# One fused attention + MLP + routed-expert kernel: first chunk and main expert 304 tokens wide in place of 288

## The chip, the core and the metric

The kernel runs on one core of a Trainium2 chip. The metric is the device time of one execution in microseconds; lower is better. A profiler recorded one execution of the kernel before, and all rows below come from it.

## The reference, cut to what matters

```python
def reference(**kwargs):
    attn_out = _attn_ref(...)                 # 2 x 8 heads, 576 positions, 64 wide: local + memory part
    x = attn_out.transpose(0, 2, 1, 3).reshape(1152, 512)
    x = _moe_ref(x, w_in, w_out)              # 512 -> 2048 -> 512
    return _moe2_ref(x, w_gate, w1, w2, 288)  # 8 experts, 512 -> 1024 -> 512

# _moe_ref: h = x @ w_in; g = h where h >= 1, 0 where h <= -1, else (h + 1)**2 / 4; return g @ w_out
# _moe2_ref: each token goes to the expert with its largest logit (x @ w_gate). An expert
# takes its first 288 tokens in order; the others give rows of zeros.
# A kept token's row is gate * (relu(x @ w1[e]) @ w2[e]), gate its softmax share.
```

An expert's later tokens are dropped, so a row of the output is zero unless its token is among the first 288 of its expert.

## The kernel before, in words

The 1152 tokens are held feature-major, as `xT`. After the attention the first layer (`w_in`, 2048 wide) runs over four chunks of 288 tokens. The products of the first layer, of the first chunk's second layer (`first_result`) and of the main expert are made as three matmuls each, from a high and a low part of either factor (`hidden`, `first_result`, `main_first`, `main_second`). For each chunk PE makes 8 pairs of column tiles in turn (`d` = 0 to 7); VectorE clips (`clip`), ACT applies the bias and the square, VectorE adds (`add_terms`).

Only the first chunk is carried through `w_out` to the second layer's input `x2T`. The other chunks' tokens only need their expert's number, for which `w_out @ w_gate` is built once and applied (`logits`). The expert of token 0 is the main expert: all 288 tokens of the first chunk go through it, and `main_id` scatters those that chose it.

Between the matmuls of a chunk the routing runs: `token_logits`, `choose`, `positions`, `place`, `ranks`, `rank_tokens`. Every token that is kept by an expert and was not handled with the first chunk gets a rank on a list (`left`, `slot_l`). From all four chunks VectorE builds one-hot rows (`hot`), and PE makes the list of at most 32 tokens with 12 small matmuls at the end of the main expert's first layer (`list_tokens`). `name_jobs` names the main expert and up to two others.

The few listed tokens (`few_...`) are gathered by POOL from `x_d`, the attention's output that VectorE turned (`turn_x`) and SP stored (`store_rows`) through two buffers, `x_rows`. They go through the whole first layer again (`few_hidden`, then the products at line 2189), and through three experts (`few_first`, `few_second`): the main one, whose weights are in place, and two others, whose weights SP loads late, with the first layer's weights reloaded ahead of them. Should the list be too long or more experts be needed, all engines enter `work`, which runs whole experts (`jobs_of`).

The order of the work on each engine is written out by hand, one program for each; engines wait on semaphores. PE's order at the end is main expert, second layer of the few, the main expert's rows (`expert_rows`), three first and three second products of the few; VectorE scales the rows (`row_out`), POOL scatters them, and last it scatters the few tokens' pieces.

Of the kernel before, what the change touches and what calls it, by code (L numbers as in the profile page):

```python
# [4 lines left out]
F32 = mybir.dt.float32  # L5
F32R = mybir.dt.float32r
BF16 = mybir.dt.bfloat16
I32 = mybir.dt.int32
# [5 lines left out]
def build_program(nc, q, k, v, m_prev, z_prev, beta, w_in, w_out, w_gate, w1, w2, out, capacity):  # L14
# [33 lines left out]
    assert N % CHUNK == 0 and CHUNK <= 512  # L48
# [6 lines left out]
    with ctx:  # L55
# [32 lines left out]
        wout, _, _ = sb("wout", [P, FT, DM], F32)  # L88
# [7 lines left out]
        ones_f, _, _ = sb("ones_f", [1, P], F32)  # L96
# [10 lines left out]
        X_SIZE = 4 * KT * CHUNK  # L107
        x_hi = [sb(f"x_hi{n}", [P, KT, CHUNK], F32R)[0] for n in range(2)]
        x_lo = [sb(f"x_lo{n}", [P, KT, CHUNK], F32R)[0] for n in range(2)]
        assert X_SIZE % 32 == 0 and 4 * S <= X_SIZE and D == 64 and S % 32 == 0  # L110
# [9 lines left out]
        EARLY = (offset[0] - phase) // (8 * CHUNK) - 2  # L120
# [9 lines left out]
        tailmask, _, _ = sb("tailmask", [P, S], F32)  # L130
# [9 lines left out]
        z_rows, _, _ = sb("z_rows", [NPAIR, 2 * D], F32)  # L140
        gate_mem, _, _ = sb("gate_mem", [P, BH], F32)
# [8 lines left out]
        assert S == 2 * CHUNK and NR == slot_tiles  # L150
# [6 lines left out]
        sq = [sb(f"sq{n}", [P, 2, CHUNK], F32)[0] for n in range(2)]  # L157
        g_raw, g_at, _ = sb("g_raw", [P, FT, CHUNK], F32)
        lgT, _, _ = sb("lgT", [P, CHUNK], F32)
# [3 lines left out]
        reused = offset[0]  # L163
        GSLOTS = (reused - x_rows_at) // (4 * CHUNK)
        g_hi, _, _ = sb("g_hi", [P, GSLOTS, CHUNK], F32R, at=x_rows_at)
        g_lo, _, _ = sb("g_lo", [P, FT, CHUNK], F32R, at=g_at)
        x2T, x2T_at, _ = sb("x2T", [P, DT, CHUNK], F32)
        row, _, _ = sb("row", [ST, NCH, NR, ROW], F32)
        main_gate, _, _ = sb("main_gate", [ST, NR], F32)
        main_id, _, _ = sb("main_id", [ST, NR], I32)  # L170

        lg, _, _ = sb("lg", [ST, NR, E], F32)
        ex, _, _ = sb("ex", [ST, NR, E], F32)
        eq, _, _ = sb("eq", [ST, NR, E], F32)
        pick, _, _ = sb("pick", [ST, NR, E], F32)
# [6 lines left out]
        lseen, _, _ = sb("lseen", [ST, 1], BF16)  # L182
        lsum, _, _ = sb("lsum", [ST, 1], F32)
# [3 lines left out]
        assert NCH == 4 and 4 * NR * P + 4 * P <= 4 * DM  # L187
        hot = [sb(f"hot{n}", [ST, NR, P], BF16, at=(wg_rep_at, zero_at)[n // 2] + 2 * NR * P * (n % 2))[0] for n in range(NCH)]
        wg_pad, _, _ = sb("wg_pad", [P, KT, 32], F32, at=zero_at)
        few_iota, _, _ = sb("few_iota", [ST, P], F32, at=zero_at + 4 * NR * P)  # L190
        parts, _, _ = sb("parts", [ST, NTOK, PARTS], BF16)
# [3 lines left out]
        col_hot, _, _ = sb("col_hot", [E, E + 1], BF16)  # L195
        col_name, _, _ = sb("col_name", [E, P], BF16)
        scal, _, _ = sb("scal", [1, 4], F32)
        jobs, _, _ = sb("jobs", [1, 3, E + 1], I32)
# [5 lines left out]
        few_e, _, _ = sb("few_e", [P, OTHERS + 1], F32)  # L204
        few_eq, _, _ = sb("few_eq", [P, OTHERS + 1], F32)
        few_gate, _, _ = sb("few_gate", [P, OTHERS + 1], F32)
# [7 lines left out]
        y_few, _, _ = sb("y_few", [P, DM_PART], F32, at=zero_at)  # L214
# [7 lines left out]
        assert 4 * DT * F + 4 * ET * DM <= min(4 * KT * DFF, 4 * NPAIR * S + 16 * KT * CHUNK)  # L222
# [14 lines left out]
        x2_hi, _, _ = sb("x2_hi", [P, DT, CHUNK], F32R, at=x_rows_at)  # L237
        x2_lo, _, _ = sb("x2_lo", [P, DT, CHUNK], F32R, at=x2T_at)
        yT, _, _ = sb("yT", [P, DT, SLOTS], F32, at=x2T_at)

        offset[0] = phase
        h_hi, _, _ = sb("h_hi", [P, ET, SLOTS], F32R)
        h_lo, _, _ = sb("h_lo", [P, ET, SLOTS], F32R)
        later_at = offset[0]
        hT, _, _ = sb("hT", [P, ET, SLOTS], F32, at=phase)
        x_few, _, _ = sb("x_few", [P, DM_PART], F32)
        x_fewT, _, _ = sb("x_fewT", [P, KT, FEW], F32)
        g_few, _, _ = sb("g_few", [P, DM], F32)
# [114 lines left out]
        s_scal = sem("s_scal")  # L363
        s_job = sem("s_job")
# [30 lines left out]
        s_fh = sem("s_fh")  # L395
        s_fc = sem("s_fc")
        s_fre = sem("s_fre")
        s_fsq = sem("s_fsq")
        s_fg = sem("s_fg")
        s_fgte = sem("s_fgte")  # L400
        s_f2 = sem("s_f2")
        s_f2e = sem("s_f2e")
# [7 lines left out]
        s_tabj = sem("s_tabj")  # L410
        s_jid = sem("s_jid")
# [5 lines left out]
        x_d = nc.dram_tensor("x_d", [N, DM], F32, kind="Internal").ap()  # L417

# [43 lines left out]
        STATIC = 16 * slot_tiles  # L462

        def jobs_of(eng, work, first=None):

            eng.wait_ge(s_job, 2)
            number = eng.value_load(jobs[0:1, 2, 0:1], min_val=0, max_val=E)
# [9 lines left out]
        GATE = ("sum", "eps", "gate", "tok", "exp", "p0", "rest0", "p1", "rest1", "p2")  # L477
        PLACE = ("left", "over", "lsum", "slotf", "slot")
        END = ("slot_l", "lseen")
        FIRST = CHOOSE + ("first", "prod", "pos", "csum", "seen", "hot", "hprod", "handled") + PLACE + ("mtmp", "mid"  # L480
                          ) + GATE + ("mgate",) + END + ("base", "cols", "other", "done", "named", "listed")
        MIDDLE = ("prod", "pos", "csum", "seen", "bprod", "bsum", "pos2") + PLACE
        STEPS = (FIRST, CHOOSE + MIDDLE + GATE + END + ("listed",), CHOOSE + MIDDLE + GATE + END + ("listed",),
                 CHOOSE + GATE + MIDDLE + END + ("listed",))
# [4 lines left out]

        def turns_of(c):  # L490

            return ((), (0, 1), (2, 3, 4), (5, 6, 7))[c]
# [37 lines left out]
        def _(sp):  # L530
# [75 lines left out]
            def store_rows(j):  # L606

                sp.wait_ge(s_xre, j + 1)
                b, m = divmod(j, KT)
                for a in range(4):  # L610
                    sp.dma_start(x_d[b * S:(b + 1) * S, a * P + 32 * m:a * P + 32 * m + 32].rearrange("(g t) c -> t g c", t=32),
                                 x_rows[j % 2][32 * a:32 * a + 32, :].rearrange("t (g c) -> t g c", c=32)).then_inc(s_xst[j % 2], 16)

            for j in turns_of(1):
                store_rows(j)
# [5 lines left out]
            for j in range(turns_of(2)[0], NPAIR):  # L621
                store_rows(j)
# [7 lines left out]
            sp.wait_ge(s_fh, 1)  # L630
            first_weights(2, others[1])
            second_weights(2, others[1])

            def work(n):

                sp.wait_ge(s_kye, 1)
                sp.wait_ge(s_out, STATIC + 16 * slot_tiles * n)
                sp.wait_ge(s_scat, 16 * NTOK)
                e = sp.value_load(jobs[0:1, 0, bass.ds(n, 1)], min_val=0, max_val=E - 1)
                sp.dma_start(tab_job[:, :, :],  # L640
                             slots_d[bass.ds(e * SLOTS, SLOTS), :].rearrange("(r p) c -> p r c", p=ST)).then_inc(s_tabj, 16)
                sp.dma_start(win_raw[:, :, :], w_in.rearrange("(k p) f -> p k f", p=P)).then_inc(s_win, 16)
                first_weights(0, e)
                second_weights(0, e)
# [3 lines left out]
        def h_bank(d):  # L648

            return (bank_a, bank_b)[d % 2][:, :].rearrange("p (t c) -> p t c", t=2)[:, :, 0:CHUNK]  # L650
# [7 lines left out]
        row_banks = list(f_bank[0:3])  # L658
        list_ps = bank_o[:, 112:112 + PARTS]
        col_ps, cum_ps = bank_o[0:E, 120:122], bank_o[0:E, 122:123]  # L660
        names_ps, sum_ps = bank_o[:, 128:128 + E + 1], bank_o[0:1, 140:142]
# [15 lines left out]
        k_banks = (bank_pt[0], bank_pt[1], bank_t)  # L677
# [5 lines left out]
        def x_of(c):  # L683

            return xT[:, c // 2 * KT:c // 2 * KT + KT, c % 2 * CHUNK:c % 2 * CHUNK + CHUNK]
# [1588 lines left out]
```

## Time and profile before

| | us |
|---|---|
| three runs | 305.80, 304.77, 305.71 |
| median | 305.71 |
| the profiled execution's own time | 305.79 |
| its span, first to last instruction | 304.0 |
| PE busy in it | 295.7 (97%) |

The span lies inside the execution's time; the difference of 1.8 us is start and end. Line numbers in rows are those of the kernel before. PE is the matmul engine, PEld its weight load, DVE is VectorE, ACT ScalarE, POOL GpSimd and SP SyncE.

### The profile page before, as it was taken

What the parts mean: (1) busy time and instruction counts of PE and PEld (TensorE: products, weight loads), DVE (VectorE), ACT (ScalarE), POOL (GpSimd) and SP (SyncE); (2) the same over time, 40 slices, a digit from 0 to 9 for tenths busy, and PEclk for the clock granted to TensorE, in tenths of its full rate; (3) what the DMA queues carried; (4) which work ended last, traced back from release to release, by engine and by line L of the source; (5) the groups of instructions that cost most, each with busy time, mean ns of one, the idle gap of its engine ahead of it and who ended that gap; (6) DMA issues with size and microseconds to landing.
All of it is one profiled execution on the core that took longest, in us unless ns stands there. A gap on an engine that the chain in (4) does not pass through costs nothing.

```text
span 304.0 us, 7107 instructions
## 1 busy us (share of the span) xinstructions
PE 295.7 (97%) x2741; PEld 247.6 (81%) x2741; DVE 211.0 (69%) x575; ACT 154.9 (51%) x348; POOL 136.7 (45%) x155
## 2 busy tenths in 40 slices
PE   7998999999999999999999999999999999999993
PEld 6675677667667988887999998999989898996872
DVE  4998888978876467897885557855785559782420
ACT  1887768768777244655561444345344546601110
POOL 5787998999799100463782003003212334020031
PEclk9999999999999999999999999999999999999999
DMA  8999888972457500000000408651015019339970
GB/s 164 157 202 227 219 131 195 214 150 98 154 143 187 173 2 2 0 2 2 0 2 0 80 0 293 263 91 28 0 25 88 8 17 382 156 117 394 403 285 7
DMA packets 75047, 38.47 MB, mean 127 GB/s; under 512 B 66008, under 2 KB 66016, under 8 KB 73988
## 3 DMA queue, kind: packets, MB, share of 16 engines
q1 hardware_dynamic: 72340, 36.74, 45.1%
q10 hardware_dynamic: 2416, 0.59, 1.0%
q0 software_dynamic: 256, 0.67, 0.6%
q8 instruction: 22, 0.36, 0.5%
q14 instruction: 13, 0.11, 0.1%
HBM read 32.66 MB, written 5.39 MB: 125 GB/s over the span
## 4 chain that ended last, share of the span: by engine, by line
PE 94%; ACT 2%; DVE 1%; issue 1%; POOL 1%; POOLq 0%; DVEq 0%
PE bank_a L1864 18%; PE bank_b L1864 17%; PE bank_out L1821 5%; PE bank_b L1924 4%; PE bank_pt L1924 4%; PE bank_pt L1776 4%; PE bank_b L1724 3%; PE bank_a L1724 3%; PE bank_a L2111 2%; PE bank_a L2101 2%; PE bank_out L1897 2%; PE bank_b L2101 2%; PE bank_b L2111 2%; PE bank_out L2210 2%; PE bank_out L1989 1%; PE bank_out L1818 1%
## 5 line engine op out<-in xcount | busy, mean ns | idle before, releaser
L728 POOL TENSOR_SCALAR prob<-prob,rl,gate_loc 128x512 f32<-128x512 f32 (+3 forms) x64 | 41.6, 668 | 7.1 <-DVE rl L1253 7.0
L1864 PE MATMUL bank_a<-x_hi,win_hi 128*128 128x288 f32 x128 | 39.3, 307 | 0.0
L1864 PE MATMUL bank_b<-x_hi,win_hi 128*128 128x288 f32 x128 | 38.2, 298 | 0.0
L1864 PE MATMUL bank_b<-x_lo,win_hi 128*128 128x288 f32 x128 | 38.0, 297 | 0.0
L1864 PE MATMUL bank_b<-x_hi,win_lo 128*128 128x288 f32 x128 | 38.0, 297 | 0.0
L1864 PE MATMUL bank_a<-x_hi,win_lo 128*128 128x288 f32 x128 | 38.0, 297 | 0.0
L1864 PE MATMUL bank_a<-x_lo,win_hi 128*128 128x288 f32 x128 | 38.0, 297 | 0.0
L991 ACT ACTIVATE g_raw<-bank_a,biases 128x576 f32<-128x576 f32 x16 | 11.9, 743 | 49.5 <-DVE sq L1337 49.5
L917 ACT ACTIVATE prob<-prob,negmax 128x512 f32<-128x512 f32 (+3 forms) x64 | 35.0, 549 | 0.0
L757 POOL TENSOR_TENSOR x_lo<-xT,x_hi 128x1152 fp32r<-128x1152 f32 x4 | 10.6, 2660 | 50.5 <-ACT x_hi L936 50.5
L812 POOL TENSOR_TENSOR w_lo<-w_sb,w_hi 128x512 fp32r<-128x512 f32 x8 | 11.4, 1429 | 48.2 <-ACT w_hi L1034 48.2
L1343 DVE TENSOR_TENSOR g_raw<-g_raw,sq 128x576 f32<-128x576 f32 x32 | 31.5, 984 | 0.5 <-ACT sq L992 0.5
L1864 PEld LDWEIGHTS bank_a<-x_hi,win_hi 128*128 128x128 f32 x128 | 24.1, 188 | 3.5 <-issue 3.4
L825 POOL TENSOR_TENSOR wo_lo<-wout,wo_hi 128x512 fp32r<-128x512 f32 x16 | 21.9, 1384 | 10.5 <-ACT wo_hi L1007 10.5
L1337 DVE TENSOR_SCALAR sq<-bank_a 128x576 f32<-128x576 f32 x16 | 12.0, 749 | 20.7 <-PE bank_a L1864 20.7
L1864 PEld LDWEIGHTS bank_b<-x_hi,win_hi 128*128 128x128 f32 x128 | 24.1, 188 | 0.5 <-issue 0.5
L992 ACT ACTIVATE sq<-sq,biases 128x576 f32<-128x576 f32 x32 | 24.5, 766 | 0.0
L1864 PEld LDWEIGHTS bank_a<-x_lo,win_hi 128*128 128x128 f32 x128 | 24.1, 189 | 0.0
L1864 PEld LDWEIGHTS bank_b<-x_lo,win_hi 128*128 128x128 f32 x128 | 24.1, 188 | 0.0
L1864 PEld LDWEIGHTS bank_a<-x_hi,win_lo 128*128 128x128 f32 x128 | 24.0, 188 | 0.0
L1864 PEld LDWEIGHTS bank_b<-x_hi,win_lo 128*128 128x128 f32 x128 | 24.0, 188 | 0.0
L991 ACT ACTIVATE g_raw<-bank_b,biases 128x576 f32<-128x576 f32 x16 | 11.9, 742 | 20.1 <-DVE sq L1337 20.1
(336 smaller groups left out, 789.5 us busy)
## 6 DMA issues: line engine op xcount, KB each, us to landing
w_sb<-in_moe_w_dram SPq DMA_DIRECT2D x6, 2048.0 KB, 11.9
win_raw<-in_moe_w_in_dram SPq DMA_DIRECT2D x4, 1024.0 KB, 6.0
wout<-in_moe_w_out_dram SPq DMA_DIRECT2D x4, 1024.0 KB, 6.0
win_raw<-in_moe_w_in_dram SPq DMA_DIRECT2D x1, 4096.0 KB, 13.6
out_dram<-zero_row SPq DMA_DIRECT2D x8, 288.0 KB
x_d<-x_rows SPq DMA_DIRECT2D x32, 72.0 KB, 2.1
v_sb<-in_v_dram SPq DMA_DIRECT2D x16, 128.0 KB, 2.6
qn<-in_q_dram SPq DMA_DIRECT2D x24, 72.0 KB, 5.5
```

The lines of the kernel that those rows point to most:

```text
L728: pool.tensor_scalar(prob[u][:, h, :], prob[u][:, h, :], rl[:, c:c + 1], gate_loc[:, 2 * j + h:2 * j + h + 1], ALU.mult, ALU.mult).then_in ...
L825: pool.tensor_tensor(wo_lo[:, f % WSLOTS, :], wout[:, f, :], wo_hi[:, f % WSLOTS, :], ALU.subtract).then_inc(s_wol, 1)
L917: last = act.activation(p, p, ACT.Exp, scale=-1.0, bias=negmax[:, c:c + 1], accum_out=rsum[:, c:c + 1])
L991: act.activation(g_raw[:, 2 * d:2 * d + 2, :], h_bank(d), ACT.Relu, bias=biases[:, 1:2]).then_inc(s_re, 1)
L992: act.activation(sq[d % 2][:, :, :], sq[d % 2][:, :, :], ACT.Square, scale=0.5, bias=biases[:, 0:1]).then_inc(s_sq, 1)
L1343: dve.tensor_tensor(g_raw[:, two, :], g_raw[:, two, :], sq[d % 2][:, :, :], ALU.add).then_inc(s_g, 1)
L1724: last = pe.matmul(s_part(i, u, h), qT[i % 2][part, u * P:(u + 1) * P], kT[i % 2][part, 0:(u + 1) * P], start=True, stop=True)
L1776: last = pe.transpose(dst[:, c * P:(c + 1) * P], prob[u][:, h, c * P:(c + 1) * P], ident[:, :])
L1821: last = pe.matmul(bank_t[part, c * P:NFULL * P], v_sb[j % 2][:, c, h, :], probT[:, h, c * KSTEP + c * P:c * KSTEP + NFULL * P], start=Fal ...
L1864: last = pe.matmul(h_bank(d)[:, t, :], w[:, m, f:f + P], x[c % 2][:, m, :], start=(m == 0 and n == 0), stop=(m == KT - 1 and n == 2))
L1924: last = pe.matmul(y_bank[m], w[:, f % WSLOTS, part], x, start=(f == 0 and n == 0), stop=(f == FT - 1 and n == 2))
L2101: last = pe.matmul(e_bank(f)[:, 0:SLOTS], w, x[:, m, :], start=(m == 0 and n == 0), stop=(m == DT - 1 and n == 2))
```

## The change: what it does, and the diff

Chunk 0 has 304 tokens and chunk 1 has 272, so the first two still end at token 576. `first_result` and the main expert take 304 tokens, whose last 16 make a fourth row tile. For those 16, chunk 2 of the routing works out which the main expert keeps (`xprod` to `xid`, `xgate`).

The list holds only tokens of the first 288 that chose another expert. It is made once, in the middle of chunk 2, from 3 matmuls, and named at the start of chunk 3. The second-layer input of the first 288 tokens is turned and stored too (`x2_d`, four more turns in the same two buffers), and the few tokens are gathered from there. Their first and second layer products go, as does the main expert among the few. The weights of one other expert are asked for when the first layer is done, in place of a reload of `w_in`; those of the other when the main expert's first layer is done.

`expert_rows` comes after the two first products, VectorE's turns of `h_few` come ahead of `row_out`, and POOL's fourth scatter and one more wait come ahead of the job count. `work` runs over all eight experts when the guard is set: more than 32 listed, more than two other experts, or kept tokens beyond the 288 first and the added ones. Its list names and `w_out` are loaded anew there. Several small tiles move to other addresses.

```diff
-    assert N % CHUNK == 0 and CHUNK <= 512
+    EXT = 16
+    WMAX = CHUNK + EXT
+    WIDTHS = (WMAX, CHUNK - EXT) + (CHUNK,) * (NCH - 2)
+    assert N % CHUNK == 0 and WMAX <= 512 and cap == SLOTS == CHUNK
...
-        STEPS = (FIRST, CHOOSE + MIDDLE + GATE + END + ("listed",), CHOOSE + MIDDLE + GATE + END + ("listed",),
-                 CHOOSE + GATE + MIDDLE + END + ("listed",))
+        EXTRA = ("xprod", "xsum", "xin", "over", "xover", "slotf", "slot", "xid")
+        STEPS = (FIRST, CHOOSE + MIDDLE + EXTRA + GATE + ("xgate",), CHOOSE + MIDDLE + PLACE + GATE,
+                 CHOOSE + GATE + MIDDLE + PLACE)
...
+        X2_TURNS = range(4, 4 + KT)
+        NTURN = NPAIR + KT
+        LAST_STORE = 16 * 4 * NTURN // 2
...
-            return ((), (0, 1), (2, 3, 4), (5, 6, 7))[c]
+            return ((), (0, 1, 2, 3), (4, 5, 6, 7, 8), (9, 10, 11))[c]
...
             sp.wait_ge(s_h, ND * NCH)
-            sp.dma_start(win_raw[:, :, :], w_in.rearrange("(k p) f -> p k f", p=P)).then_inc(s_win, 16)
-            sp.wait_ge(s_job, 1)
-            others = [sp.value_load(jobs[0:1, 0, k:k + 1], min_val=0, max_val=E - 1) for k in range(1, OTHERS + 1)]
+            first_weights(2, others[1])
+            second_weights(2, others[1])
             sp.wait_ge(s_eh, ET)
             first_weights(1, others[0])
             second_weights(1, others[0])
-            sp.wait_ge(s_fh, 1)
-            first_weights(2, others[1])
-            second_weights(2, others[1])
...
             x_lo_part(3)
+            for n in range(2):
+                pool.wait_ge(s_xst[n], 16 * 4 * (X2_TURNS[-1] + 1) // 2)
+            pool.wait_ge(s_fid, 1)
+            quarters = x2_d.rearrange("n (a w) -> (n a) w", a=GROUPS)
+            pool.indirect_dma_start(out=x_few[:, :], out_offset=None, in_=quarters[:, :],
...
             for i in range(2, 6):
                 first_lo(i)
...
-            for r in range(slot_tiles):
+            for r in range(slot_tiles + 1):
                 pool.wait_ge(s_ere, r + 1)
-                to_out(y_row[r][:, :], main_id[:, r:r + 1]).then_inc(s_out, 16)
+                n = row_count(r)
+                to_out(y_row[r][0:n, :], main_id[0:n, r:r + 1]).then_inc(s_out, 16)
+
+            for n in range(2):
+                pool.wait_ge(s_xst[n], LAST_STORE)
...
+                if n in X2_TURNS:
+                    dve.transpose(x_rows[n % 2][:, 0:CHUNK], x2T[:, n - X2_TURNS[0], 0:CHUNK]).then_inc(s_xre, 1)
+                else:
+                    dve.transpose(x_rows[n % 2][:, :], xT[:, pair_of(n), :]).then_inc(s_xre, 1)
...
+                    if c == 1 and d == ND:
+                        rank_tokens()
+                    if c == 2 and d == 5:
+                        few_table()
+                    if c == 3 and d == 1:
+                        few_names()
...
             dve.wait_ge(s_fx, 16)
-            dve.transpose(x_fewT[:, :, :].rearrange("p m w -> p (m w)"), x_few[:, :]).then_inc(s_fte, 1)
-            dve.wait_ge(s_fh, 1)
-            dve.tensor_scalar(c_few[:, :], bank_pt[0][:, :], -1.0, 1.0, ALU.max, ALU.min).then_inc(s_fc, 1)
...
+            dve.transpose(x2_fewT[:, :, :].rearrange("p m w -> p (m w)"), x_few[:, :]).then_inc(s_fte, 1)
...
+            for k in range(1, OTHERS + 1):
+                turn_few(k)
...
+            for r in range(slot_tiles + 1):
                 row_out(r)
...
-                            last = pe.matmul(h_bank(d)[:, t, :], w[:, m, f:f + P], x[c % 2][:, m, :],
+                            last = pe.matmul(h_bank(d, WIDTHS[c])[:, t, :], w[:, m, f:f + P], x_part(x, c)[:, m, :],
...
-                    if c > 0 and d == 7:
-                        ranks(c)
+                    if c == 1 and d == 7:
+                        ranks()
+                    if c == 2 and d == 4:
+                        list_tokens()
+                    if c == 3 and d == 0:
+                        name_others()
...
-                        last = pe.matmul(e_bank(f)[:, 0:SLOTS], w, x[:, m, :], start=(m == 0 and n == 0), stop=(m == DT - 1 and n == 2))
+                        last = pe.matmul(e_bank(f)[:, 0:WMAX], w, x[:, m, :], start=(m == 0 and n == 0), stop=(m == DT - 1 and n == 2))
...
                 if f == 6:
-                    ranks(NCH)
-                if f == 7:
-                    list_tokens()
+                    count_all()
...
                 main_second(f, range(DT))
                 if f == 0:
-                    name_jobs()
-                if f == 4:
-                    few_hidden()
-            main_second(ET - 1, range(DT))
-
-            pe.wait_ge(s_fgte, 1)
-            for f in range(FT):
-                for g in range(GROUPS):
-                    last = pe.matmul(bank_o[FEW * g:FEW * (g + 1), 0:P].rearrange("p (t c) -> p t c", c=FEW), g_fewT[:, f, :],
-                                     strided(wout[:, f, :], g), start=(f == 0), stop=(f == FT - 1))
-            last.then_inc(s_f2, 1)
-            expert_rows(0, range(slot_tiles))
-            pe.wait_ge(s_f2e, 1)
+                    sum_left()
...
-            for k in range(OTHERS + 1):
+            for k in range(1, OTHERS + 1):
                 few_first(k)
-            for k in range(OTHERS + 1):
+            expert_rows(0, range(slot_tiles + 1))
+            for k in range(1, OTHERS + 1):
                 few_second(k)
```

## Rows read from the trace of the kernel before

**Rows 1.** The page's first part: busy us (share of the span) xinstructions of each engine.

```profile
PE 295.7 (97%) x2741; PEld 247.6 (81%) x2741; DVE 211.0 (69%) x575; ACT 154.9 (51%) x348; POOL 136.7 (45%) x155
```

**Rows 2.** Chain of waits, chunks and first result: start us, us, what, matmuls.

```profile
162.84 0.79 PE bank_pt L1924 x6
...
217.02 3.19 PE bank_b L1864 x24
220.22 0.01 PE bank_out L1978
...
220.27 0.09 PE bank_out L1981 x2
```

**Rows 3.** Timeline, POOL and VectorE: start us, us, instruction, idle time before and releaser.

```profile
150.12 1.30 POOL L825 TENSOR_TENSOR wo_lo<-wout,wo_hi 128x512 fp32r<-128x512 f32 x1 [0.29 <-ACT wo_hi L1007]
...
153.58 1.32 DVE L1571 TENSOR_TENSOR g_lo<-g_raw,g_hi 128x288 fp32r<-128x288 f32 x1 [0.27 <-ACT g_hi L1077]
...
202.80 0.77 DVE L1371 STREAM_TRANSPOSE x_rows<-xT 128x576 f32<-128x576 f32 x1
```

**Rows 4.** Chain of waits, from the list to the end.

```profile
265.62 0.39 PE bank_out L2149 x12
...
274.52 3.57 PE bank_pt L2169 x32
278.09 1.00 PE bank_a L2111 x6
279.10 0.80 PE bank_b L2111 x6
...
283.10 3.63 PE bank_out L2189 x128
286.73 1.01 PE bank_a L2120 x8
287.74 0.54 PE bank_b L2120 x4
...
291.86 1.73 PE bank_out L2200 x32
293.59 4.35 PE bank_out L2210 x155
297.94 0.37 issue
298.31 1.31 PE bank_out L2210 x37
...
299.64 0.30 DVE y_few L1675
...
300.75 1.01 POOL out_dram L882
```

**Rows 5.** DMA issues: destination and source, engine, count, size, median us to landing.

```profile
win_raw<-in_moe_w_in_dram SPq DMA_DIRECT2D x1, 4096.0 KB, 13.6
...
x_d<-x_rows SPq DMA_DIRECT2D x32, 72.0 KB, 2.1
```

**Rows 6.** Timeline, row scatters, turn of h_few, SP's issues and the job list.

```profile
167.09 4.88 SPq L611 DMA_DIRECT2D x_d<-x_rows  x8
...
268.30 0.15 DVE L1594 TENSOR_SCALAR jobs<-bank_out 1x9 int32<-1x9 f32 x1
...
269.75 0.41 SPq L600 DMA_DIRECT2D w_sb<-in_moe_w_dram  x1
...
287.34 1.40 DVE L1667 TENSOR_SCALAR y_row<-bank_a,main_gate 96x512 f32<-96x512 f32 x2 [0.23 <-PE bank_a L2120]
289.00 0.96 POOL L859 DMA_INDIRECT out_dram<-y_row,main_id  x1 [19.47 <-DVE y_row L1667]
290.26 0.92 POOL L859 DMA_INDIRECT out_dram<-y_row,main_id  x1 [0.31 <-issue]
...
294.17 0.45 DVE L1673 STREAM_TRANSPOSE h_fewT<-h_few 128x256 f32<-128x256 f32 x1 [1.28 <-ACT h_few L1116]
```

More of the change, by code:

```diff
@@ L106, in build_program @@
         x_at = offset[0]
[L107 to L110, printed above, removed]
+        X_SIZE = 4 * KT * WMAX
+        x_hi = [sb(f"x_hi{n}", [P, KT, WMAX], F32R)[0] for n in range(2)]
+        x_lo = [sb(f"x_lo{n}", [P, KT, WMAX], F32R)[0] for n in range(2)]
+        assert X_SIZE % 32 == 0 and 8 * S <= X_SIZE and D == 64 and S % 32 == 0
         phase = offset[0]
@@ L149, in build_program @@
         ND = FT // 2
-        assert S == 2 * CHUNK and NR == slot_tiles
+        assert S == 2 * CHUNK == sum(WIDTHS[0:2]) and NR == slot_tiles
         DT, ET = KT, F // P
@@ L186, in build_program @@
         slot_l, _, _ = sb("slot_l", [ST, NR], F32)
-        assert NCH == 4 and 4 * NR * P + 4 * P <= 4 * DM
-        hot = [sb(f"hot{n}", [ST, NR, P], BF16, at=(wg_rep_at, zero_at)[n // 2] + 2 * NR * P * (n % 2))[0] for n in range(NCH)]
+        assert NCH == 4 and 4 * P + 4 * P <= 4 * DM
+        hot, _, _ = sb("hot", [ST, NR, P], BF16, at=wg_rep_at)
         wg_pad, _, _ = sb("wg_pad", [P, KT, 32], F32, at=zero_at)
-        few_iota, _, _ = sb("few_iota", [ST, P], F32, at=zero_at + 4 * NR * P)
-        parts, _, _ = sb("parts", [ST, NTOK, PARTS], BF16)
+        y_few, _, _ = sb("y_few", [P, DM_PART], F32, at=zero_at)
+        few_iota, _, _ = sb("few_iota", [ST, P], F32, at=zero_at + 4 * P)
+        x_few, _, _ = sb("x_few", [P, DM_PART], F32, at=zero_at + 8 * P)
+        x2_fewT, _, _ = sb("x2_fewT", [P, DT, FEW], F32, at=zero_at + 12 * P)
+        parts, _, _ = sb("parts", [ST, NR, PARTS], BF16)
         rest, _, _ = sb("rest", [ST, 2, NR], F32)
@@ new lines, in count_jobs, with copy_yt @@
+                dve.wait_ge(s_scal, 4)
+                dve.tensor_scalar(job_n[:, :], scal[:, 5:6], float(E), None, ALU.mult).then_inc(s_job, 1)
+            for i in range(2, ET):
+                second_lo(i)
+                if i == 4:
+                    count_jobs()
+            dve.wait_ge(s_fx, 16)
+            dve.transpose(x2_fewT[:, :, :].rearrange("p m w -> p (m w)"), x_few[:, :]).then_inc(s_fte, 1)
+            def copy_yt(m):
+                dve.wait_ge(s_ey, m + 1)
+                dve.tensor_copy(yT[:, m, :], e_bank(m)[:, 0:WMAX]).then_inc(s_eye, 1)
@@ L1938, in first_logits @@
                 for m in range(KT):
-                    last = pe.matmul(bank_t[32 * m:32 * m + 32, 0:CHUNK], wg_pad[:, m, :], x2T[:, m, :], start=True, stop=True)
+                    last = pe.matmul(bank_t[32 * m:32 * m + 32, 0:WMAX], wg_pad[:, m, :], x2T[:, m, :], start=True, stop=True)
                 last.then_inc(s_xl1, 1)
@@ L1969, in positions, with ranks @@
                 last.then_inc(s_pos, 1)
-            def ranks(c):
-                pe.wait_ge(s_r, step_no(c, "over"))
-                if c in (1, NCH):
-                    pe.matmul(col_ps[:, 0:1], seen[:, :], ones[:, 0:1], start=True, stop=True)
-                if c == 1:
-                    pe.matmul(col_ps[:, 1:2], chosen[:, 0, :], first_row[:, 0:1], start=True, stop=True)
-                pe.matmul(bank_o[0:ST, 80:80 + NR], ones[:, :], lseen[:, 0:1].to_broadcast([ST, NR]), start=True, stop=False)
-                last = pe.matmul(bank_o[0:ST, 80:80 + NR], before[:, :], left[:, :], start=False, stop=False)
+            def ranks():
+                pe.wait_ge(s_r, step_no(1, "over"))
+                pe.matmul(col_ps[:, 0:1], seen[:, :], ones[:, 0:1], start=True, stop=True)
+                pe.matmul(col_ps[:, 1:2], chosen[:, 0, :], first_row[:, 0:1], start=True, stop=True)
+                pe.matmul(bank_o[0:ST, 80:80 + NR], before[:, :], left[:, :], start=True, stop=False)
                 for r in range(NR - 1):
@@ L1983, in ranks, with list_tokens, name_others, count_all @@
                 last.then_inc(s_rank, 1)
+            def list_tokens():
+                pe.wait_ge(s_r, step_no(1, "listed"))
+                pe.wait_ge(s_col, 2)
+                pe.matmul(cum_ps, before[0:E, 0:E], col_later[:, :], start=True, stop=True).then_inc(s_cum, 1)
+                for r in range(NR):
+                    last = pe.matmul(list_ps, hot[:, r, :], parts[:, r, :], start=(r == 0), stop=(r == NR - 1))
+                last.then_inc(s_list, 1)
+            def name_others():
+                pe.wait_ge(s_col, 3)
+                pe.wait_ge(s_tab, 1)
+                pe.matmul(names_ps, col_name[:, :], col_hot[:, :], start=True, stop=True).then_inc(s_name, 1)
+            def count_all():
+                pe.wait_ge(s_r, step_no(NCH, "seen"))
+                pe.matmul(total_ps, seen[:, :], ones[:, 0:1], start=True, stop=True).then_inc(s_tot, 1)
+            def sum_left():
+                pe.wait_ge(s_col, 4)
+                pe.matmul(sum_ps, biases[0:E, 1:2], col[:, 3:6], start=True, stop=False)
+                pe.matmul(sum_ps[:, 2:3], biases[0:ST, 1:2], ext_in[:, :], start=False, stop=True).then_inc(s_sum, 1)
             def keep_running(n):
@@ L2110, in main_second @@
                     for n, (w, x) in enumerate(((w2_hi[:, f, part], h_hi), (w2_hi[:, f, part], h_lo), (w2_lo[:, f, part], h_hi))):
-                        last = pe.matmul(e_bank(m)[:, 0:SLOTS], w, x[:, f, :], start=(f == 0 and n == 0), stop=(f == ET - 1 and n == 2))
+                        last = pe.matmul(e_bank(m)[:, 0:WMAX], w, x[:, f, :], start=(f == 0 and n == 0), stop=(f == ET - 1 and n == 2))
                     if f == ET - 1:
@@ L2138, in route_between @@
                 if f == 6:
-                    ranks(NCH)
-                if f == 7:
-                    list_tokens()
-            def list_tokens():
-                pe.wait_ge(s_r, step_no(NCH, "listed"))
-                pe.wait_ge(s_col, 2)
-                pe.matmul(cum_ps, before[0:E, 0:E], col_later[:, :], start=True, stop=True).then_inc(s_cum, 1)
-                for n in range(NTOK):
-                    last = pe.matmul(list_ps, hot[n // NR][:, n % NR, :], parts[:, n, :], start=(n == 0), stop=(n == NTOK - 1))
-                last.then_inc(s_list, 1)
-            def name_jobs():
-                pe.wait_ge(s_col, 5)
-                pe.wait_ge(s_tab, 1)
-                pe.matmul(names_ps, col_name[:, :], col_hot[:, :], start=True, stop=True)
-                pe.matmul(sum_ps, biases[0:E, 1:2], col[:, 4:6], start=True, stop=True).then_inc(s_name, 1)
+                    count_all()
             def strided(w, g):
                 return w.rearrange("p (t g c) -> p g t c", g=GROUPS, c=FEW)[:, g, :, :]
-            def few_hidden():
-                pe.wait_ge(s_fte, 1)
-                pe.wait_ge(s_win, 16)
-                for m in range(KT):
-                    for g in range(GROUPS):
-                        last = pe.matmul(bank_pt[0][FEW * g:FEW * (g + 1), :].rearrange("p (t c) -> p t c", c=FEW), x_fewT[:, m, :],
-                                         strided(win_raw[:, m, :], g), start=(m == 0), stop=(m == KT - 1))
-                last.then_inc(s_fh, 1)
             pe.wait_ge(s_xh, 1)
```

473 lines of the change are left out of this document (238 added, 235 removed).

## The prediction

> **What bounds the kernel now.** I read the page's busy table first: PE is busy for 97% of the span and no other engine for more than 69% [rows 1]. A busy PE can still be a waiting PE, so next came the chain of waits in order of time. From the end of the attention to the last matmul it stays on PE, and the pieces run at one cadence: 24 matmuls of 288 columns in 3.19 us, 6 in 0.79 [rows 2], so 0.133 us each. While the first chunk's result is summed, the timeline shows POOL and VectorE idle 0.26 to 0.29 us before each of their pieces [rows 3]: they wait for PE, not PE for them. At the end the chain shows five pieces of work for few tokens, which are 32 columns wide (lines 2169, 2189, 2200, 2210, and 12 small list matmuls at 2149), the transposes of the main expert's rows (2120), one stall of 0.37 us, then VectorE's copy, POOL's scatter and its landing [rows 4]. So the price of the change is read on PE's path, except for what comes behind its last matmul.
>
> **Does the change take its short way?** Evaluating the reference on its inputs: 282 of the first 288 tokens choose expert 0, one expert 6, five expert 7; no later token chooses another; the 288th token of expert 0 is number 293. Thus 304 tokens hold the whole main expert (6 of the 16 added tokens count), the list has 6 rows of two experts, and the changed guard (kept tokens less the added ones above 288) reads exactly 288, which is not above. The long way (`work`) stays untaken.
>
> **What is removed from PE's path** [rows 4].
> - `few_hidden`: 3.57 us, and the restart behind it (the next piece takes 1.00 us where its like takes 0.80): -3.77.
> - The few tokens' second-layer sum at 2189: 3.63 us in 128 instructions: -3.63. The copy of yT that it hid now lies beneath the two remaining first products, 2 x 1.73 = 3.46 us, against two VectorE copies and two ACT copies side by side.
> - The main expert among the few: one of three first products, -1.73. The three second products take from 293.59 to 299.62, 6.03 us, with the 0.37 us stall for the last weights. 128 instructions in place of 192 at 4.35/155 = 28 ns are 3.59, and the last one's drain some 0.25: -2.19. The stall goes because one set of weights is now asked for at the end of the last chunk, where 4 MB took 13.6 us [rows 5], and the other when the main expert's first layer is done, some 14 us ahead of its use. The 4 MB reload of the first layer's weights between them is gone, so the queue is emptier.
> - Routing: three of four `ranks` (0.14 us each [rows 2]), the list from 12 to 3 matmuls (0.39 to 0.10), and about 0.1 us for a count and one more sum: -0.6. `list_tokens` and `name_others` move into chunks 2 and 3, where they cost the same on PE; what they feed is used 50 us later.
>
> **What is added to PE's path.** No row has a matmul of 304 or 272 columns. One of 304 costs at least as much as one of 288 (0 at the lower end) and at most in proportion, 16/288 of 0.133 us = 7.4 ns. Between 128 and 512 columns the time per instruction goes from 3.63/128 = 28.4 ns to 3.57/32 = 111.6 ns [rows 4], 98% of proportion, so I take 7.3 ns.
> - Chunk 0 has 192 matmuls that are wider by 16 columns, chunk 1 has 192 that are narrower by 16: 0.
> - `first_result`, 16 x 4 x 3 = 192: +1.4.
> - The main expert, 2 x 96: +1.4.
> - Four transposes for the row tile of 16: the stream is still 128 columns of the identity, 12 cost 1.01 + 0.54 - so 0.13 each: +0.53.
>
> The Trainium skill ("TensorE: Matmul & The Clock Gate", section "Wait — 56ns, not 53.3ns?") has a warm stream start a matmul every N / 2.4 GHz plus about 2.5 ns. By that, an estimate, 16 columns are 6.7 ns and the two terms 2.6 us together, not 2.8; but it would give 122 ns at 288 columns, and the trace has 133, so I stay with the rows.
>
> Sum on PE: 2.8 + 0.53 - 3.77 - 3.63 - 1.73 - 2.19 - 0.6 = -8.6 us.
>
> **What lies beside PE's path.** Wider pieces of VectorE and ACT in chunk 0 and `first_result` grow 6%; VectorE's 1.32 us then is 1.39 against PE's 1.68 per tile, still covered [rows 2, 3]. POOL's piece has no token columns and does not grow. VectorE turns 12 tiles in place of 8 through two buffers, and each turn waits for the store two turns back. A store is four issues of 4.88/8 = 0.61 us and lands 2.1 us after the last [rows 5, 6]: 4.5 us. Two steps of a chunk are 2 x 3.19 us, so the store is there; in the trace of before the turn at 202.80 that had the same wait started without idle time [rows 3]. In chunk 2 a turn now stands ahead of `choose`, 0.7 us; PE asks for its answer a whole tile (3.19 us) later. Queued behind a late turn on VectorE are the clips that free PE's banks. Against that three `listed` steps and three sets of `parts` go. SP issues four more stores, before it waits for anything new; the store that ACT's `x2_hi_part` waits for stays the third turn of chunk 3. POOL's gather moves ahead of `first_lo(2)`; it waits for the x2 stores and for `few_row`, both from chunk 2, and what is queued behind it is needed only in chunk 3: 0.
>
> **What is late next.** Let T be the end of the last first product. Before, the three rows' scaling and scatters were done while PE still had the few tokens; now the rows come after the first products, and VectorE has the two turns of h_few ahead of them. By the rows, the turn ends T + 1.03 (294.62 - 293.59), a row takes 0.70, POOL starts 0.92 us after the first (288.08 to 289.00) and repeats every 1.26 [rows 4, 6]: four scatters start at T + 2.65 to T + 6.43, the last ends T + 7.35. PE ends at T + 2.07 + 3.59 + 0.25 = T + 5.9, and with 1.13 us as before (299.62 to 300.75) the last scatter would start at T + 7.0. POOL is not free: at least 0.3 us between two scatters [rows 6] makes it 0.6 us late. Between them now also stands the read of the job count and its branch, which no row shows on POOL. It costs nothing if it runs ahead, and at most the 1.3 us from the job list's write (268.45) to SP's next issue (269.75), which holds two such reads [rows 6]. So +0.6 to +1.9; I take +1.0, since it is one read.
>
> The Trainium skill ("Perfetto Trace Analysis", section "DMA Instruction — SWDGE (GPSIMD)") says that the sequencer decodes on while the DSPs still write descriptors. By that, the read would lie beneath the fourth scatter and the lateness be 0.6; the rows do not show it.
>
> **Sum.** -8.6 + 1.0 = -7.6 us against the profiled execution's own 305.79 us (span 304.0 and 1.8 around it): 298.2 us. The median of the runs shown is 305.71, 0.08 below, so it serves for both. About 0.5%, 1.5 us, is what a measurement of this kernel can tell from no change; its runs lie 1.0 us apart.
>
> **Rivals.**
> - *The scatters hide, or wider matmuls cost less.* For it: the fourth scatter has 16 rows, not 96. Against: the 0.3 us between scatters. With no lateness 297.2; with half the price of the columns too, 295.8.
> - *The routing waits in the chunks.* The new steps of chunk 2 (five for the added tokens, six of `few_table`) stand in VectorE's queue ahead of clips. For it: VectorE has the next clip on hand as soon as PE is done, with 1 to 2 us to spare. Against: PE runs two tiles ahead of the bank it needs. Each overrun costs up to 1 us, in two or three places: 299.5 to 301.
> - *Slower: the ring of two row buffers decides.* Place: turns 2, 3 and 6 to 8. From a landing of 2 x 3.19 - 2.44 - 0.77 = 3.2 us on, VectorE stands, and each further us is paid by up to five turns. At 5 us landing, 9 us are lost, more than the gain: 307. Against: 2.1 us median, and x2 stores have half the bytes.
> - *It does not do what it says.* If the guard misread 288, all eight experts run: weights of 12 MB each at 13.6 us per 4 MB, 41 us, eight times: over 600 us. Against: the sums are of small whole numbers.
>
> **Chances.** Forecast 0.55; hidden scatters or cheap columns 0.20; routing waits 0.18; ring 0.04; guard 0.02; a balance near nothing by several at once 0.01. Faster 0.94, same 0.02, slower 0.04. The range takes the first two cases and most of the third: 295.9 to 300.6.
>
> **What would show it.** Gone: lines like 2169 and 2189, and a third of 2200 and 2210, no stall among the second products. `first_result` at 0.84 us per 6 matmuls; chunk 1 at 3.02 per 24, chunk 0 at 3.37. Four scatters back to back with the last one right behind, not behind the copy of y_few. Wrong if chain pieces by VectorE or SP appear within the chunks, if 304 columns cost the same as 288, or if POOL idles before the last scatter.

## The result and the profile after

| | before | after |
|---|---|---|
| runs (us) | 305.80, 304.77, 305.71, 304.39 | 295.59, 296.12, 297.24, 296.14 |
| median | 305.24 | 296.13 |
| the profiled execution's own time, its span | 305.79, 304.0 | 295.59, 293.9 |

The ratio is 0.971, with a 95% interval of 0.968 to 0.974: 9.1 us between the medians, where 7.6 were forecast. A second series, below, gave 0.969 (0.966 to 0.971).

The busy line of the page reads as before [rows 1]: PE is the engine that counts, with 272 matmuls fewer.

```profile
span 293.9 us, 6552 instructions
...
PE 284.6 (97%) x2469; PEld 240.5 (82%) x2469; DVE 205.6 (70%) x548; ACT 153.4 (52%) x345; POOL 136.2 (46%) x156
```

The chain of waits of the kernel after (start us, us, what, matmuls) shows the wider pieces, the short list and the end:

```profile
155.40 0.83 PE bank_pt L1972 x6
...
208.48 0.09 PE bank_pt L2034
208.57 0.16 PE bank_pt L2036 x3
...
265.07 0.84 PE bank_a L2186 x6
...
278.17 0.84 PE bank_b L2186 x6
279.01 3.59 PE bank_pt L2237 x64
282.60 1.01 PE bank_a L2196 x8
283.61 0.87 PE bank_b L2196 x8
284.48 3.67 PE bank_out L2247 x128
...
288.18 0.30 DVE y_few L1719
...
288.87 0.85 POOL out_dram L882
...
290.03 1.01 POOL out_dram L910
```

Against [rows 4]: the pieces of 3.57 and 3.63 us are gone, two of three first products are left (3.59), and two of three second products (3.67, no stall in them). Six matmuls of 304 columns take 0.83 to 0.84 us where six of 288 took 0.79 to 0.80 [rows 2, 4]. From 97.97, where the first chunk begins, to 288.15 every piece of the chain is PE's. Then comes what is new: between VectorE's copy and the last scatter stands a scatter of rows. POOL's timeline (start us, us, instruction, idle time before and releaser) shows it as the fourth of four:

```profile
285.16 0.96 POOL L882 DMA_INDIRECT out_dram<-y_row,main_id  x1 [30.48 <-DVE y_row L1714]
286.43 0.92 POOL L882 DMA_INDIRECT out_dram<-y_row,main_id  x1 [0.30 <-DVE y_row L1714]
287.65 0.92 POOL L882 DMA_INDIRECT out_dram<-y_row,main_id  x1 [0.30 <-issue]
288.87 0.85 POOL L882 DMA_INDIRECT out_dram<-y_row,main_id  x1 [0.30 <-issue]
290.03 1.01 POOL L910 DMA_INDIRECT out_dram<-y_few,few_id  x1 [0.30 <-issue]
```

The stretches of both traces, set against each other at the same points of the program, give where the time came from:

| stretch | before, us | after, us | change |
|---|---|---|---|
| chunk 0 and the first of chunk 1 (99.15 / 97.97 to the first result) | 39.21 | 40.23 | +1.02 |
| `first_result` (to 165.22 / 166.22) | 26.86 | 28.02 | +1.16 |
| rest of chunk 1 (to 191.07 / 190.69) | 25.85 | 24.47 | -1.38 |
| chunks 2 and 3 (to 249.65 / 249.00) | 58.58 | 58.31 | -0.27 |
| main expert, first layer, with what stands in it (to 266.00 / 265.07) | 16.35 | 16.07 | -0.28 |
| main expert, second layer (to 283.10 / 279.01) | 17.10 | 13.94 | -3.16 |
| to PE's end (299.62 / 288.15) | 16.52 | 9.14 | -7.38 |
| behind PE | 4.38 | 5.75 | +1.37 |

The sum is -8.9 us. The spans differ by 10.1; the other 1.2 lie ahead of the first chunk and are no part of the change (last section).

### The profile page after: what moved, and what is told of

Its sections match the earlier page's. It is cut to its first block, busy times and chain, and to the rows that moved or that the text cites. A ratio compares the mean times of both kernels' runs of the same rounds, so it can differ in the third digit from the quotient of the medians.

```text
span 293.9 us, 6552 instructions
## 1 busy us (share of the span) xinstructions
PE 284.6 (97%) x2469; PEld 240.5 (82%) x2469; DVE 205.6 (70%) x548; ACT 153.4 (52%) x345; POOL 136.2 (46%) x156
## 4 chain that ended last, share of the span: by engine, by line
PE 93%; ACT 2%; DVE 1%; issue 1%; POOL 1%; POOLq 0%; DVEq 0%
PE bank_a L1911 18%; PE bank_b L1911 18%; PE bank_out L1868 5%; PE bank_b L1972 5%; PE bank_pt L1972 5%; PE bank_pt L1823 4%; PE bank_b L1771 3%; PE bank_a L1771 3%; PE bank_b L2176 2%; PE bank_a L2176 2%; PE bank_a L2186 2%; PE bank_b L2186 2%; PE bank_out L1944 2%; PE bank_out L1865 1%; PE bank_b L1766 1%; PE bank_pt L1827 1%
## 5 line engine op out<-in xcount | busy, mean ns | idle before, releaser
L1911 PE MATMUL bank_a<-x_hi,win_hi 128*128 128x288 f32 (+2 forms) x128 | 39.2, 307 | 0.0
L1911 PE MATMUL bank_b<-x_hi,win_hi 128*128 128x288 f32 (+2 forms) x128 | 38.4, 300 | 0.0
L1911 PE MATMUL bank_b<-x_hi,win_lo 128*128 128x288 f32 (+2 forms) x128 | 37.9, 296 | 0.0
L1911 PE MATMUL bank_a<-x_hi,win_lo 128*128 128x288 f32 (+2 forms) x128 | 37.8, 296 | 0.0
L1911 PE MATMUL bank_b<-x_lo,win_hi 128*128 128x288 f32 (+2 forms) x128 | 37.7, 295 | 0.0
L1911 PE MATMUL bank_a<-x_lo,win_hi 128*128 128x288 f32 (+2 forms) x128 | 37.7, 295 | 0.0
L1020 ACT ACTIVATE g_raw<-bank_a,biases 128x576 f32<-128x576 f32 (+2 forms) x16 | 11.9, 742 | 48.2 <-DVE sq L1366 48.2
L1373 DVE TENSOR_TENSOR g_raw<-g_raw,sq 128x576 f32<-128x576 f32 (+2 forms) x32 | 30.7, 958 | 1.0 <-ACT sq L1021 0.8
L836 POOL TENSOR_TENSOR w_lo<-w_sb,w_hi 128x512 fp32r<-128x512 f32 x8 | 10.3, 1298 | 44.2 <-ACT w_hi L1063 44.2
L1366 DVE TENSOR_SCALAR sq<-bank_a 128x576 f32<-128x576 f32 (+2 forms) x16 | 12.0, 752 | 18.1 <-PE bank_a L1911 18.1
L1021 ACT ACTIVATE sq<-sq,biases 128x576 f32<-128x576 f32 (+2 forms) x32 | 24.5, 766 | 0.0
```

The costliest lines, as they stand in the source:

```text
L1020: act.activation(g_raw[:, 2 * d:2 * d + 2, 0:w], h_bank(d, w), ACT.Relu, bias=biases[:, 1:2]).then_inc(s_re, 1)
L1021: act.activation(sq[d % 2][:, :, 0:w], sq[d % 2][:, :, 0:w], ACT.Square, scale=0.5, bias=biases[:, 0:1]).then_inc(s_sq, 1)
L1366: dve.tensor_scalar(sq[d % 2][:, :, 0:w], h_bank(d, w), -1.0, 1.0, ALU.max, ALU.min).then_inc(s_c, 1)
L1373: dve.tensor_tensor(g_raw[:, two, 0:w], g_raw[:, two, 0:w], sq[d % 2][:, :, 0:w], ALU.add).then_inc(s_g, 1)
L1911: last = pe.matmul(h_bank(d, WIDTHS[c])[:, t, :], w[:, m, f:f + P], x_part(x, c)[:, m, :], start=(m == 0 and n == 0), stop=(m == KT - 1 an ...
```

## The experiments

**The kernel after once more.** No edit; it is what the next three are set against.

> The changed kernel once more, as the measure for the runs beside it. Both theories: 0.970 of the kernel before, about 296.1 us. On the 1.2 us by which its profile starts the first chunk sooner (97.97 against 99.15 us): if that is a chance of the start, the first 18 identity transposes and the turn of k vary between some 4.2 and 5.3 us from run to run whatever the kernel; if it is the change, every run of this kernel and its variants shows the shorter time.

Measured: 296.31 us (295.66 to 296.96), ratio 0.969 (0.966 to 0.971). In this execution the first chunk began at 99.14, as in the kernel before, so the early start of the first profile was a chance of that execution (last section), and this chain can be read against [rows 4] without a shift. Its end:

```profile
280.18 3.59 PE bank_pt L2237 x64
283.77 1.01 PE bank_a L2196 x8
284.78 0.87 PE bank_b L2196 x8
285.65 3.67 PE bank_out L2247 x128
...
290.04 0.85 POOL out_dram L882
...
291.19 1.01 POOL out_dram L910
```

PE ends 10.3 us earlier than before (299.62 to 289.32), and 0.9 are given back behind it: the span is 294.6.

**The main expert's rows between the two first products.**

```diff
-            for k in range(1, OTHERS + 1):
-                few_first(k)
+            few_first(1)
             expert_rows(0, range(slot_tiles + 1))
+            few_first(2)
```

VectorE's turns of `h_few` move to either side of `row_out` in the same way.

> The main expert's rows are turned between the two first products of the few, and VectorE scales them ahead of the second turn of h_few. Theory (the last scatter waits for POOL, which is busy with the four row scatters): the row scatters start about 1.8 us sooner, POOL is free before y_few is there, and the last scatter starts 0.75 us sooner against PE's end; with a shorter landing up to 1.4 us: 0.7 to 1.4 us faster than the changed kernel. Rival (the end is PE and a landing that no order changes, or the second products now wait for h_few): no faster, 0 to 0.5 us slower.

Measured: 295.73 us (294.80 to 295.94), ratio 0.966 (0.964 to 0.969). POOL's timeline:

```profile
287.15 0.86 POOL L882 DMA_INDIRECT out_dram<-y_row,main_id  x1 [0.30 <-issue]
289.30 1.01 POOL L910 DMA_INDIRECT out_dram<-y_few,few_id  x1 [1.30 <-DVE y_few L1719]
```

The fourth scatter now ends 1.3 us ahead of the last one, which waits for VectorE's copy, 1.14 us behind PE's end at 288.16. The same PE end gave a last scatter at 290.03 before the edit: 0.73 us of queue are gone, as the theory of a busy POOL has it. On the medians it is 0.6, just under the 0.7 to 1.4 expected, and the intervals of this run and of the one before overlap, so the size rests on the trace.

**Eight added tokens in place of sixteen.**

```diff
-    EXT = 16
+    EXT = 8
```

> The first chunk has 296 tokens in place of 304 (chunk 1 has 280); six tokens past 288 are needed, so the short way holds. Theory (PE pays per column): 192 matmuls of the first result by 3.0 ns and 192 of the main expert by 3.3 ns, 1.2 us faster than the changed kernel. Rival 1 (columns are paid in steps of 16 or 32): 0 or 2.4 us. Rival 2 (the end is POOL's, not PE's): below 0.5 us, as the tail then keeps its time.

Measured: 295.13 us (294.36 to 295.42), ratio 0.964 (0.962 to 0.967): 1.2 us less than with sixteen, as the theory has it and neither rival. The two intervals overlap slightly, so the size rests on the trace: from the first chunk (98.77) to PE's end (287.77) this run takes 189.00 us, where the kernel after takes 190.18. The second layer of the main expert shows the price of the columns by itself. In this chain it goes from 265.01 to 278.62:

```profile
265.01 0.82 PE bank_a L2186 x6
...
278.62 3.59 PE bank_pt L2237 x64
```

That is 13.61 us against 13.94 with sixteen. 0.33 us over 96 matmuls are 3.4 ns for 8 columns, 6.9 for 16. The matmuls of the other two wider pieces give back less: those of `first_result` 0.51 us over 192, 2.7 ns for 8 columns, those of the main expert's first layer 0.21 over 96, 2.2 ns.

**Both.**

> Both edits. Theory: the two gains are at different places and add up, 1.9 to 2.6 us faster than the changed kernel, about 294 us. Rival: the earlier PE end only moves the wait to POOL or to the second turn of h_few, and the sum falls short by 0.5 us or more.

Measured: 294.61 us (294.21 to 294.78), ratio 0.962 (0.960 to 0.965). Its interval lies clear of the kernel after's in the same series (0.966 to 0.971), 1.7 us faster. That is less than the 1.9 to 2.6 expected, but it is what the two edits gave singly (0.6 and 1.2), so they do add up. It is the fastest version here.

**Only the products taken out of the kernel before.** All loads and waits stay.

```diff
-                for m in range(KT):
+                for m in range(1):
...
-            for f in range(FT):
+            for f in range(1):
```

> The kernel before with only a quarter of the matmuls at 2169 and a sixteenth of those at 2189 (the few tokens' layer is left incomplete); loads, waits and order stay. Theory A (PE's sum is all): 2.7 and 3.4 us go, the copy of yT comes out from under 2189 for some 0.6 us: 5.5 us faster than before, ratio 0.982. Theory B (the second expert's weights then set the end): they are asked for 2.7 us sooner and land that much sooner at best, so PE stands ahead of the last products: 2.7 us faster or less, ratio 0.991 or more.

Measured: 304.68 us (304.29 to 305.73, 12 runs), ratio 0.997 (0.996 to 0.999), 0.8 us by the ratio and 1.1 between the medians. PE's work of some 6 us is gone, and the time hardly moves. The chain of waits tells why:

```profile
273.45 1.04 PE bank_pt L2169 x8
...
274.65 14.62 DMA w_sb<-in_moe_w_dram
...
289.31 3.18 PE bank_out L2200 x32
292.50 5.29 PE bank_out L2210 x192
```

PE is at its last first product at 285.04, where it was at 291.86 before [rows 4]; 1.0 of the 6.8 us is an earlier start (the first chunk began at 98.11), 5.8 are the edit. There PE stands 4.27 us for the weights of the second other expert, as its timeline says:

```profile
289.31 3.18 PE L2200 MATMUL bank_out<-w_sb,x_fewT 128*32 128x256 f32 x32 [4.27 <-DMA w_sb<-in_moe_w_dram]
```

These weights are asked for when the few tokens' first layer is done, at 274.65 here and at 278.29 in the kernel before. Asked for 3.6 us sooner, they do not land sooner. By the completions recorded in the two traces, the four loads for the other experts end one behind the other, about 6 us apart, in both, and this one, the third, ends at 289.27 here and at 289.25 before, where PE came to its product at 291.86, 2.6 us later. When they are there, the 32 matmuls take 3.18 us where they took 1.73 [rows 4]. The windows of this kernel (us, busy us and count of PE, PEld, VectorE, ACT, POOL, then granted clock, DMA share, GB/s) show the DMA engines full and the granted clock down:

```profile
280.00:285.00 5.00, 5.00 (x76) 3.17 (x76) 2.69 (x5) 0.47 (x1) 2.11 (x3) 1.00 1.04 406
285.00:290.00 5.00, 0.73 (x12) 0.40 (x12) 0.45 (x1) 0.47 (x1) 0.69 (x1) 0.85 1.03 408
290.00:295.00 5.00, 5.00 (x128) 3.72 (x124) 0.45 (x1) 0.47 (x1) 0.00 (x0) 0.81 0.75 276
```

4.27 us of waiting and 1.45 of slower matmuls give back 5.7 of the 5.8 us. The 0.8 us that stay come nearly all from the second products, which take 5.29 us without a stall where they took 6.03 with one [rows 4]. So in the kernel before the weights lay only 2.6 us ahead of PE, and what was taken from PE beyond that (3.2 us, and the 1.0 of the earlier start) comes back as a wait. The same windows of the kernel before show the queue as full, while PE did not stand:

```profile
280.00:285.00 5.00, 5.00 (x96) 4.83 (x98) 2.26 (x4) 0.99 (x3) 0.00 (x0) 1.00 1.04 405
285.00:290.00 5.00, 5.00 (x112) 3.78 (x108) 2.38 (x4) 0.00 (x0) 0.96 (x1) 1.00 1.03 394
290.00:295.00 5.00, 5.00 (x126) 3.59 (x122) 1.33 (x3) 1.42 (x3) 1.84 (x2) 1.00 0.90 332
```

The last load of the kernel before, the second-layer weights of that expert, bears on the 0.37 us stall at 297.94 [rows 4]. SP issues it at 278.76, and no load of expert weights in this trace takes more than 16.5 us from issue to landing:

```profile
278.76 0.46 SPq L604 DMA_DIRECT2D w_sb<-in_moe_w_dram  x1
...
DMA to landing us min/median/max: 7.7/11.9/16.5
```

So it is down by 295.3, 2.6 us ahead of the stall. The stall also stands 27 products into that expert's 64, and the program waits for weights only ahead of the first.

**The kernel after with both experts' weights asked for late.** The opposite edit: the products are gone, as in the change, but the load that it had moved to the end of the last chunk goes back behind the other one.

```diff
-            first_weights(2, others[1])
-            second_weights(2, others[1])
             sp.wait_ge(s_eh, ET)
             first_weights(1, others[0])
             second_weights(1, others[0])
+            first_weights(2, others[1])
+            second_weights(2, others[1])
```

> The changed kernel, but the second of the two other experts' weights is asked for behind the first, when the main expert's first layer is done, in place of 16 us sooner. Theory (the earlier load is what lets the second products run without a stall): 8 MB asked for at 265.2 us, at 300 to 400 GB/s, are there at 286 to 292 us; the second first product needs its half at 280.8 and the last second product at 286.3: 0.5 to 5 us slower than the changed kernel, with PE standing ahead of the few products. Rival (the place of the loads is worth nothing, the matmuls left out are all): within 0.3 us.

Measured: 301.57 us (301.24 to 302.49), ratio 0.987 (0.985 to 0.989). That is 5.3 us above the next run, which shares its series and is as fast as the kernel after, and a little beyond the 0.5 to 5 expected. The chain:

```profile
267.71 18.28 DMA w_sb<-in_moe_w_dram
...
286.04 3.64 PE bank_pt L2237 x32
289.67 1.03 PE bank_a L2196 x4
```

```profile
286.04 3.64 PE L2237 MATMUL bank_pt<-w_sb,x_fewT 128*32 128x256 f32 x32 [3.90 <-DMA w_sb<-in_moe_w_dram]
```

PE stands 3.90 us ahead of the second first product, as the timeline's line says. The 32 matmuls behind it take 3.64 us in place of 1.8 (64 took 3.59 above). The windows of this kernel around it, and of the kernel after:

```profile
280.00:285.00 5.00, 2.13 (x34) 0.96 (x33) 0.45 (x1) 1.20 (x3) 0.00 (x0) 0.92 1.02 403
285.00:290.00 5.00, 3.96 (x34) 1.75 (x35) 0.00 (x0) 0.26 (x1) 0.00 (x0) 0.50 1.02 374
```

```profile
270.00:275.00 5.00, 5.00 (x38) 5.00 (x37) 0.75 (x2) 0.00 (x0) 0.00 (x0) 1.00 1.02 397
275.00:280.00 5.00, 5.00 (x49) 4.43 (x51) 0.89 (x2) 0.84 (x2) 0.00 (x0) 1.00 0.56 207
280.00:285.00 5.00, 5.00 (x89) 3.50 (x83) 2.27 (x5) 0.95 (x2) 0.00 (x0) 1.00 0.02 5
```

In the kernel after every load is down before its use. By the completions in its trace, the weights that were asked for early landed at 258.42 and 263.63. Those asked for at 265.24, for the first product at 279.01, landed at 274.23, 4.8 us ahead. The last load landed at 279.57, 4.9 us ahead of the second products at 284.48. Without the early load the change would have brought 4 us in place of 9.

**No turns and stores of the second layer's input.** The gather reads the attention's rows.

```diff
-        X2_TURNS = range(4, 4 + KT)
-        NTURN = NPAIR + KT
+        X2_TURNS = ()
+        NTURN = NPAIR
...
-            return ((), (0, 1, 2, 3), (4, 5, 6, 7, 8), (9, 10, 11))[c]
+            return ((), (0, 1, 2, 3), (4,), (5, 6, 7))[c]
```

> The changed kernel without the four turns and sixteen stores of the second layer's input; the few tokens are gathered from the attention's rows in their place (so their few rows of the output are wrong). Theory (all of it lies beside PE): within 0.4 us of the changed kernel. Rival (the ring of two row buffers holds VectorE in chunks 1 and 2): 0.5 to 2 us faster.

Measured: 296.26 us (296.03 to 296.37), ratio 0.969 (0.967 to 0.971): no difference from the kernel after. The four turns, their sixteen stores and the ring of two buffers lie beside PE. In the kernel after, VectorE's timeline has each turn of a tile without idle time ahead of it:

```profile
202.30 0.47 DVE L1402 STREAM_TRANSPOSE x_rows<-x2T 128x288 f32<-128x288 f32 x1
205.48 0.47 DVE L1402 STREAM_TRANSPOSE x_rows<-x2T 128x288 f32<-128x288 f32 x1
209.19 0.77 DVE L1404 STREAM_TRANSPOSE x_rows<-xT 128x576 f32<-128x576 f32 x1
```

## Why the prediction came out, point by point

The time lay in the range and the direction was right: the products that went were on PE's path, the columns that came were paid there, and POOL became the last thing to wait for. PE's sum was 1.7 us too small: it came to -10.3 (in the run with the same start 299.62 to 289.32), not -8.6.

- **Few tokens' two layers and the restart, the first product** (-3.77, -3.63, -1.73): as written. The stretches hold no other change of that size, and 3.59 us for two first products stand against 3.59 + 1.73 for three.
- **Second products** (-2.19): 6.03 us went to 3.67, -2.36. The 0.25 us allowed for a drain behind the 3.59 came to 0.08. The prediction put the stall down to the last weights. That reading was wrong: they were down 2.6 us before it, and the row itself says only "issue" [rows 4]. What the stall was is open; it is also gone in the run with the products taken out, and no run took it away alone.
- **Columns** (+2.8): mis-sized by 0.5. `first_result` paid 1.16 us over 192 matmuls, 6.0 ns for 16 columns. The first layer of the main expert went from 13.57 to 14.10 us in its eight pieces, 5.5 ns. The second layer, without the restart, went from 13.10 to 13.70, 6.3 ns. Together 2.3 us. Proportion (7.4 ns) was too high. The Trainium skill's rule ("TensorE: Matmul & The Clock Gate", section "Wait — 56ns, not 53.3ns?") gives 6.7 ns for the slope, an estimate from that page; the steps from 288 to 304 lie below both. Of the three steps from 296 to 304 only the second layer's, 6.9 ns for 16, agrees with it; the others are 5.3 and 4.4.
- **Four transposes** (+0.53): +0.33. Sixteen took 1.01 + 0.87 us, twelve 1.01 + 0.54.
- **Routing** (-0.6): -0.8. Around the products of the main expert's first layer 2.78 us (16.35 - 13.57) went to 1.97 (16.07 - 14.10), as the list (0.09 + 0.39) and the rank products left.
- **Chunks 2 and 3** (0 but for routing): -0.27. Their routing is no shorter, as the list (0.09 + 0.16) and the names (0.11) now stand where two sets of rank products stood. The first-layer matmuls, 288 wide as before, take 52.06 us where they took 52.37; why is open.
- **Chunks 0 and 1** (0): +1.02 and -1.38, so -0.36 is left. The columns do not quite balance: 16 more cost 1.22 us over chunk 0's 192 matmuls, 6.4 ns each, and 16 fewer gave back 1.52 over chunk 1's 192, 7.9 ns each. Why is open.
- **Behind PE** (+0.6 to +1.9, taken +1.0): +1.4 in the first profile, +0.9 in the second. The last scatter was 0.75 us and 0.74 us later than 1.13 us behind PE's end; its landing made up the rest (3.87 and 3.41 us from its start to the span's end, 3.25 before). The read of the job count costs nothing: the gap ahead of the last scatter is the 0.30 us that stands between any two. This is as the Trainium skill ("Perfetto Trace Analysis", section "DMA Instruction — SWDGE (GPSIMD)") has it, that the sequencer decodes on beneath a scatter; by that the prediction had 0.6, and the queue came to 0.75.

**What the prediction lacked** is seen only in the experiments. It priced the few tokens' products as if each microsecond of PE were one of time. It did look whether the loads of the kernel after land in time (13.6 us against some 14), but put no more than the 0.37 us stall down to them. Taken alone, some 6 us of these products bring 0.8. The step "the stall goes because one set of weights is now asked for at the end of the last chunk" was no small term but the condition of the others: with the load late, 5.3 us of the gain are gone. The number came out because the change did both. A look at the end of the kernel before would have shown it: the DMA share is 1.03 and 1.04 from 280 to 290, and the weights landed 2.6 us ahead of their product, while 7.4 us of work (-3.77 and -3.63) were to go from in front of it.

Of the rivals, *scatters hide* fell (0.75 us of queue, gone in the run with the rows early), and *cheap columns* was right in sign: they cost a fifth less, not half. *Routing waits* did not come: the chain has no piece of another engine between the first chunk and PE's end. The *ring of two buffers* cost nothing. The guard did not fire: POOL's four row scatters and one few scatter, and no other, stand in the timeline.

## What to carry to other kernels

Before counting a piece of PE as time saved, look at what the next piece needs and when that lands. Where a load's queue is full up to its use, removing PE's work turns into waiting, and the gain comes only if the load moves as well. When a long tail of PE is cut, the small work that hid behind it (here four scatters of rows) is the next to be late, and it is worth moving it forward in the same edit.

## What the runs showed of the hardware that was not expected

- **The start varies by 1.2 us between executions of one program.** The first matmuls on the chip, 18 transposes on the identity, took 4.10 us before, 3.53 in the first profile of the kernel after and 4.10 in its second:

```profile
2.04 4.10 PE L1989 MATMUL bank_out<-ident 128*128 128x128 f32 x18 [2.04 <-POOL ident L693]
```

```profile
2.06 3.53 PE L2060 MATMUL bank_out<-ident 128*128 128x128 f32 x18 [2.06 <-POOL ident L717]
5.43 0.80 PE L1780 MATMUL bank_out<-ident,k_rows 128*128 128x128 f32 x5
```

```profile
2.06 4.10 PE L2060 MATMUL bank_out<-ident 128*128 128x128 f32 x18 [2.06 <-POOL ident L717]
5.96 1.36 PE L1780 MATMUL bank_out<-ident,k_rows 128*128 128x128 f32 x5
```

  The first chunk began at 99.15, 97.97 and 99.14. What differs is PE's clock. The transposes start 213 ns apart; in the first profile of the kernel after this goes on to 4.87 us, and from there they start 109 ns apart, while in the other two all 18 are 213 ns apart. The traces' first record of the granted clock, 1.00 (2.4 GHz), is at 7.50, 4.87 and 7.50 us; by the spacing, PE ran at the lower level (1.2 GHz) until then. In all nine profiles, of either kernel, the first chunk begins the later the later that record stands (4.87 to 7.68 us, 97.97 to 99.25). A gain of 1 us needs either more runs or two profiles with the same start.
- **A wait for weights costs PE more than its length.** After standing 3.90 us, PE's next 32 matmuls ran at a granted clock of 0.50, which is 1.2 GHz, and took 3.64 us in place of 1.8. After 4.27 us they took 3.18, at 0.85 and 0.81 in the windows around them. A quarter to a third of the price of a late load (1.45 of 5.7 us, 1.8 of 5.7) is paid after it has landed.
